# Squares of one batch's rows moved from ScalarE to GpSimd, and its expert choices moved behind the attention steps

## What was changed

Six `square` calls of ScalarE, spread over the steps of the last pair of heads, are taken out. GpSimd makes the same sums of squares once it is through with the operands of head 15: in two groups of three tiles it squares 3 x 512 elements per partition into a new buffer `SQ`, halves the width with eight additions, and writes three sums with a ninth. `SQ` lies where the operands A1 and A2 of even heads lay, and for that the operands are allocated in another order. ScalarE waits for both groups before the root. VectorE's choices of the first batch, until now in two parts at steps 0 and 3 of the last head, are made in one piece after the last head's steps, ahead of the wait for the last head's results.

```diff
--- before.py
+++ after.py
@@ -39,7 +39,7 @@
 PREPS = 5
 LAG = 3
 ONE = 1.0 + 1e-6
-SQUARES = 2 * JT
+SQUARES = JT
 ONEHOTS, SHIFTED = 24, 39
 WHY = "counts and offsets of a partition of the tokens"
 
@@ -123,10 +123,10 @@
         QK = [esb(f"QK{i}", [P, JT, 2, D]) for i in range(2)]
         V = [esb(f"V{i}", [P, JT, D]) for i in range(2)]
         VS = [esb(f"VS{i}", [P, JT, 2, D], F32R) for i in range(2)]
-        A1 = [esb(f"A1_{i}", [P, S], F32R) for i in range(2)]
-        A2 = [esb(f"A2_{i}", [D + C, S], F32R) for i in range(2)]
-        B1 = [esb(f"B1_{i}", [P, S], F32R) for i in range(2)]
-        B2 = [esb(f"B2_{i}", [D + C, S], F32R) for i in range(2)]
+        with nc.sbuf_tensor("SQ", [P, GT, DM], F32) as SQ:
+            pass
+        A1, A2, B1, B2 = zip(*((esb(f"A1_{i}", [P, S], F32R), esb(f"A2_{i}", [D + C, S], F32R),
+                                esb(f"B1_{i}", [P, S], F32R), esb(f"B2_{i}", [D + C, S], F32R)) for i in range(2)))
         PR = [esb(f"PR{i}", [P, S]) for i in range(2)]
         PTH = [esb(f"PTH{i}", [P, JT, GT * P], F32R) for i in range(2)]
         PTL = [esb(f"PTL{i}", [P, JT, GT * P], F32R) for i in range(2)]
@@ -188,7 +188,7 @@
         os_done, rs_done, xo_done, last_part = sem("os_done"), sem("rs_done"), sem("xo_done"), sem("last_part")
         raw_in = [[sem(f"raw_in{n}_{i}") for i in range(4)] for n in range(2)]
         w_high, w_low = sem("w_high"), sem("w_low")
-        tau_in, xs_scaled = sem("tau_in"), sem("xs_scaled")
+        tau_in, xs_scaled, norm_step, norms_left = sem("tau_in"), sem("xs_scaled"), sem("norm_step"), sem("norms_left")
         rows_out, picks, idx_pe, idx_ready = (sem(n) for n in ("rows_out", "picks", "idx_pe", "idx_ready"))
         first_in = [sem(f"first_in{r}") for r in range(2)]
         parts_ready, gate_pe, gate_in = sem("parts_ready"), sem("gate_pe"), sem("gate_in")
@@ -750,8 +750,8 @@
 
             def square(t):
 
-                if t:
-                    act.wait_ge(r_act, t)
+                if t > JT:
+                    act.wait_ge(r_act, t - JT)
                 nc.scalar.activation(junk[:, :].rearrange("p (h d) -> p h d", d=D), features(XO[:, t, :]), ACT.Square,
                                      accum_out=nsq[:, t:t + 1]).then_inc(r_act, 1)
 
@@ -785,12 +785,6 @@
                             prep_part(h + 2, par, i - 3)
                         if i == 4:
                             store(h, 0)
-                        if end and par == 0 and i in (0, 5):
-
-                            act.wait_ge(xo_done, GROUPS // 2)
-                            square(i // 5)
-                        if far and i < GT:
-                            square(2 + i)
 
             act.wait_ge(pool_ready, 4)
             prep_part(0, 0, 0)
@@ -817,7 +811,6 @@
             with act.Fori(1, HP - 1) as pr:
                 steps(2 * pr)
             steps(HEADS - 2, end=True)
-            square(JT - 1)
             for n, t0, t1 in ((0, 0, GT - 1), (1, GT - 1, GT)):
 
                 act.wait_ge(pv_done, GROUPS + n)
@@ -832,6 +825,7 @@
 
 
             act.wait_ge(r_act, SQUARES)
+            act.wait_ge(norms_left, 2)
             nc.scalar.activation(nrm[:, :], nsq[:, :], ACT.Sqrt).then_inc(r_act, 1)
             act.wait_ge(r_dve, SHIFTED)
             nc.scalar.activation(EX[:, :, :], LG[:, :, :], ACT.Exp).then_inc(r_act, 1)
@@ -1026,6 +1020,21 @@
                 mask_rows(g)
             if dbg is not None:
                 return
+
+            pool.wait_ge(oh_done, 3 * HEADS)
+            pool.wait_ge(s_done, JT * (HEADS - 1))
+            pool.wait_ge(xo_done, GROUPS // 2)
+            for n in range(2):
+                if n:
+                    pool.wait_ge(norms_left, n)
+                x = XO[:, GT * n:GT * n + GT, 0:GCOL].rearrange("p t (h w) -> p t h w", w=HW)[:, :, :, 0:D]
+                nc.gpsimd.tensor_tensor(SQ[:, :, :].rearrange("p t (h d) -> p t h d", d=D), x, x, ALU.mult).then_inc(norm_step, 1)
+                for m in range(1, 9):
+                    w = DM >> m
+                    pool.wait_ge(norm_step, 9 * n + m)
+                    nc.gpsimd.tensor_tensor(SQ[:, :, 0:w], SQ[:, :, 0:w], SQ[:, :, w:2 * w], ALU.add).then_inc(norm_step, 1)
+                pool.wait_ge(norm_step, 9 * n + 9)
+                nc.gpsimd.tensor_tensor(nsq[:, GT * n:GT * n + GT].unsqueeze(2), SQ[:, :, 0:1], SQ[:, :, 1:2], ALU.add).then_inc(norms_left, 1)
 
             pool.wait_ge(rows_out, 48)
             pool.wait_ge(idx_ready, 1)
@@ -1170,18 +1179,15 @@
                 parts = XO[:, t0:t0 + JT, 0:GCOL].rearrange("p t (h w) -> p t h w", w=HW)[:, :, 0:heads, D:HW]
                 follows(nc.vector.tensor_reduce(LG[:, t0:t0 + JT, :], parts.rearrange("p t h e -> p t e h"), AX.X, ALU.add))
 
-            def choices(t0, part=None):
+            def choices(t0):
 
                 ts = slice(t0, t0 + JT)
                 wide = [P, JT, E]
                 a, b_ = t12[:, 0, ts], t12[:, 1, ts]
                 lg, eq = LG[:, ts, :], EQ[:, ts, :]
-                if part != 1:
-                    follows(nc.vector.tensor_reduce(a, lg, AX.X, ALU.max))
-                    follows(nc.vector.tensor_tensor(eq, lg, a.unsqueeze(2).to_broadcast(wide), ALU.is_ge))
-                    follows(nc.vector.tensor_tensor(eq, eq, desc8.unsqueeze(1).to_broadcast(wide), ALU.mult))
-                if part == 0:
-                    return
+                follows(nc.vector.tensor_reduce(a, lg, AX.X, ALU.max))
+                follows(nc.vector.tensor_tensor(eq, lg, a.unsqueeze(2).to_broadcast(wide), ALU.is_ge))
+                follows(nc.vector.tensor_tensor(eq, eq, desc8.unsqueeze(1).to_broadcast(wide), ALU.mult))
                 follows(nc.vector.tensor_reduce(b_, eq, AX.X, ALU.max))
                 follows(nc.vector.tensor_tensor(OF[:, :, ts].rearrange("p e t -> p t e"), eq, b_.unsqueeze(2).to_broadcast(wide), ALU.is_equal))
                 follows(nc.vector.tensor_copy(OE[:, :, ts], OF[:, :, ts]))
@@ -1231,8 +1237,6 @@
                             follows(nc.vector.memset(ones_b[:, :], 1.0))
                             follows(nc.vector.memset(one96[:, :, :], 1.0))
                             follows(nc.vector.memset(table[:, :, :, :].rearrange("p r e n -> p (r e n)").bitcast(F32), 0.0))
-                        if far and i in (0, 3):
-                            choices(0, i // 3)
                         if far and i == 4:
 
                             dve.wait_ge(xo_done, GROUPS - HG)
@@ -1272,6 +1276,7 @@
             follows(nc.vector.tensor_scalar(minus_a[:, :], coef[:, 0:4], -1.0, None, ALU.mult))
             follows(nc.vector.scalar_tensor_tensor(abs_b[:, :], coef[:, 4:6], -1.0, coef[:, 4:6], ALU.mult, ALU.max))
             follows(nc.vector.memset(one[:, :], ONE))
+            choices(0)
             dve.wait_ge(rs_done, 2 * GROUPS)
             for n, t0, t1 in ((0, 0, GT - 1), (1, GT - 1, GT)):
                 dve.wait_ge(back_done, GROUPS + n)
```

## The program it belongs to

```python
mask = q_assign[:, :, :, None] == k_assign[:, :, None, :]
scores = np.where(mask, scale * np.matmul(q, k.transpose(0, 1, 3, 2)), -1000000000.0)
attn = softmax(scores)                                     # written out in the reference
x = (attn @ v).transpose(0, 2, 1, 3).reshape(B * S, H * D)  # 1536 x 512
...
xn = x / (np.linalg.norm(x, axis=-1, keepdims=True) + 1e-06)
en = expert_emb / (np.linalg.norm(expert_emb, axis=-1, keepdims=True) + 1e-06)
logits = xn @ en.T / tau
expert_idx = np.argmax(logits, axis=1)
probs = softmax(logits)
gate_w = probs[np.arange(N), expert_idx]
for e in range(E):
    mask = expert_idx == e
    out[mask] = gate_w[mask, None] * (np.maximum(x[mask] @ w1[e], 0.0) @ w2[e])
...
h = x @ w_in
P = a[0] + a[1] * h + a[2] * h * h + a[3] * h * h * h
Q = 1.0 + np.abs(b[0]) * np.abs(h) + np.abs(b[1]) * h * h
return (P / (Q + 1e-06)) @ w_out
```

## Where the time went without the edit

| what | value |
|---|---|
| time, median of 3 | 763.47 us (762.94 to 763.6) |
| the profiled execution's own time | 762.85 us |
| its span in the profile | 760.8 us |
| TensorE busy | 741.4 us, 97% |
| VectorE busy | 603.6 us, 79% |
| ScalarE busy | 463.5 us, 61% |
| GpSimd busy | 392.2 us, 52% |
| the chain that ended last | TensorE 90%, VectorE 5%, ScalarE 3% |
| from 264 to 277 us: TensorE, VectorE, ScalarE, GpSimd busy | 11.36, 11.29, 11.10, 0.00 us |
| root of the sums of squares (L835) | starts at 287.22 us |

### One profiled run, no edit

How to read it: one execution, slowest core, us unless ns; L and a number is a source line. 1 busy time by engine, 2 the same in 40 slices (tenths; PEclk the granted TensorE clock), 3 DMA queues, 4 the chain that set the end, 5 groups by cost and what they waited for, 6 DMA issues and landing times.

```text
span 760.8 us, 14447 instructions
## 1 busy us (share of the span) xinstructions
PE 741.4 (97%) x4826; PEld 665.9 (88%) x4827; DVE 603.6 (79%) x1015; ACT 463.5 (61%) x896; POOL 392.2 (52%) x347
## 2 busy tenths in 40 slices
PE   8899999999999989999999999999999999999996
PEld 4799999999999976999999999978888888888884
DVE  5788888888888978867655766799999887777775
ACT  5778878778878873222122221277778777677673
POOL 3767766776656406856544653963552332224222
PEclk9999999999999999999999999999999999999999
DMA  9511111111131038585765557420000000001001
GB/s 246 135 33 32 42 31 43 39 31 31 42 116 39 1 119 297 184 283 188 252 197 184 172 201 250 150 73 1 0 1 1 29 28 1 1 0 42 14 1 55
DMA packets 70149, 68.28 MB, mean 90 GB/s; under 512 B 31704, under 2 KB 55128, under 8 KB 70112
## 3 DMA queue, kind: packets, MB, share of 16 engines
q1 hardware_dynamic: 67104, 60.31, 25.7%
q0 software_dynamic: 2080, 7.29, 2.5%
q10 hardware_dynamic: 928, 0.23, 0.1%
HBM read 56.99 MB, written 10.83 MB: 89 GB/s over the span
## 4 chain that ended last, share of the span: by engine, by line
PE 90%; DVE 5%; ACT 3%; issue 1%; DMA 1%; POOL 0%; POOLq 0%; ACTq 0%; DVEq 0%
PE PS L596 19%; PE PS L597 19%; PE PS L598 19%; PE PS L461 8%; PE PS L435 4%; PE PS L436 4%; PE PS L420 4%; PE PS L421 4%; PE PS L402 3%; PE PS L444 2%; PE PS L394 1%; PE PS L592 1%; ACT PR L748 1%; PE PS L500 1%; ACT PTH L774 1%
## 5 line engine op out<-in xcount | busy, mean ns | idle before, releaser
L965 POOL TENSOR_SCALAR w_high<-w_raw 128x1024 fp32r<-128x1024 f32 x80 | 114.7, 1455 | 74.3 <-DMA w_raw<-in_moe_w 60.3
L1063 POOL TENSOR_TENSOR HL<-U,HH 128x512 fp32r<-128x512 f32 x47 | 62.1, 1320 | 163.1 <-ACT HH L889 163.1
L1207 DVE TENSOR_TENSOR PTL<-PS,PTH 128x384 fp32r<-128x384 f32 x192 | 98.0, 552 | 32.0 <-ACT PTH L774 31.6
L774 ACT ACTIVATE PTH<-PS 128x384 fp32r<-128x384 f32 x192 | 83.6, 489 | 42.9 <-PE PS L461 42.2
L1191 DVE TENSOR_TENSOR w_low<-w_raw,w_high 128x1024 fp32r<-128x1024 f32 x75 | 107.5, 1459 | 0.9 <-issue 0.7
L1120 DVE TENSOR_REDUCE NM<-PS 128x1 f32<-128x768 f32 x96 | 90.9, 948 | 0.0
L748 ACT ACTIVATE PR<-PS,NM 128x768 f32<-128x768 f32 x96 | 87.2, 909 | 1.5 <-DVE NM L1120 1.5
L461 PE MATMUL PS<-consts,PR 128*128 128x128 f32 x576 | 80.6, 276 | 3.5 <-ACT PR L748 3.5
L596 PE MATMUL PS<-w_high,HH 128*128 128x512 f32 x192 | 74.9, 390 | 1.3 <-POOL HL L1063 0.8
L598 PE MATMUL PS<-w_high,HL 128*128 128x512 f32 x192 | 74.7, 389 | 0.0
L596 PE MATMUL PS<-LX,w_high 128*128 128x512 f32 x192 | 74.7, 389 | 0.0
(11 more groups left out here) (223 smaller groups left out, 1945.9 us busy)
## 6 DMA issues: line engine op xcount, KB each, us to landing
w_raw<-in_moe_w SPq DMA_DIRECT2D x64, 512.0 KB, 6.6
xs<-xs_dram SPq DMA_DIRECT2D x8, 578.0 KB, 3.9
w_raw<-in_moe_w_in SPq DMA_DIRECT2D x8, 512.0 KB, 6.1
w_raw<-in_moe_w_out SPq DMA_DIRECT2D x8, 512.0 KB, 5.5
QK<-in_q SPq DMA_DIRECT2D x16, 192.0 KB, 3.1
V<-in_v SPq DMA_DIRECT2D x16, 192.0 KB, 2.4
QK<-in_k SPq DMA_DIRECT2D x15, 192.0 KB, 3.3
x_dram<-XO SPq DMA_DIRECT2D x1, 1728.0 KB, 7.3
```

The costliest lines, as they stand in the source:

```text
L774: nc.scalar.activation(PTH[grp][:, 3 * hf:3 * hf + 3, at:at + P], pt_bank[hf].rearrange("p (a q) -> p a q", a=3), ACT.Copy).then_inc(pth_d ...
L965: return nc.gpsimd.tensor_scalar(HIGH[par][:, p, :], RAW[par][:, p, :], 1.0, 0.0, ALU.mult, ALU.add)
L1063: nc.gpsimd.tensor_tensor(GL[:, s % 4, :], U[s % 2][:, :], GH[:, s % 4, :].bitcast(F32), ALU.subtract).then_inc(gl_done, 1)
L1207: nc.vector.tensor_tensor(PTL[i // GT][:, 3 * hf:3 * hf + 3, at:at + P], pt_bank[hf].rearrange("p (a q) -> p a q", a=3), PTH[i // GT][:, 3 ...
```

## Expected

TensorE is busy almost throughout; only waits in the TensorE, ScalarE and VectorE chain of the last two heads and routing count. 0.6 us gained less 0.3 lost leaves 0.3 us faster: 763.2 us, between 762.3 and 764.3.

## On the chip

New time over old: 1.0112, so slower.

The changed kernel took 773.72 us (median of four: 774.12, 764.88, 773.79 and 773.66) against 763.21 us for the kernel before beside it: ratio 1.0112, 95% interval 1.008 to 1.0145, slower by 1.1%. Three of the four executions lie near 774 us, one near the time of before. The profiled execution took 774.12 us with a span of 772.3 us, 11.5 us more than before.

The account below looks back on a forecast made before the run.

Parts of the forecast that it names:

- The square in the chain costs 0.63 us: Last head: the square at 268.61 makes the exponential late; TensorE waits 0.86 us against 0.23; removing it gains 0.63 us.
- The choices behind the last head cost 0.3 us: Before the last head's normalisation: 1.42 us of choices fill 1.15 us VectorE idle, overrun 0.27, with wait's latency 0.3 us lost.
- VectorE slowed by GpSimd, a few tenths: Smaller way to a slower result: VectorE slowed while GpSimd reads beside it, a few tenths of a microsecond; no own chance.
- GpSimd needs 19 us, ends near 277, and nobody waits for it: GpSimd's squares, additions and small operations: 19 us, from 257.9 to near 277, before the root at 287.22.
- the rival priced on the other side: GpSimd's gapped rows and twenty steps cost 1.7 times the estimate, root 2 to 3 us late: 766 us; slower-by-over-0.2% chance 0.08.

## Looking back

### Why the prediction was wrong

The prediction was 763.2 us, no measurable difference, with a range of 762.3 to 764.3. Measured: 773.72 us.

**The main cause.** At 311 us, 28 us behind the last operation that the change moved (the choices end at 283.2), one VectorE subtraction of expert 0's weights (128x1024, two inputs from on-chip memory) took 9.52 us instead of 1.21. It stood still while GpSimd made eight copies of expert 1's weights in a row. TensorE waited 7.8 us for the results behind it, and its clock, 1.00 in this stretch before, was 0.59 on average over the 5 us after, at the lower level (1.2 GHz) until 325.1 us: 1.7 us more (the 3.5 us at half speed from 321.6, where the wait ended). That is 9.5 us; by the trace the first expert's matmuls begin 1.8 us late and the span ends 11.5 us late, a difference of 9.7. With a wait that keeps the copies behind expert 0's subtractions the changed kernel took 763.93 us (ten executions, none over 764.5), with a drain of GpSimd ahead of the copies 763.16, both the same as before.

**What the change had to do with it.** Not its work: the kernel before with twenty GpSimd operations on one column each, which compute nothing and end 47 us earlier, took 772.6 us in the median, and between 772.6 and 774.1 in six runs of ten. With only the choices moved the kernel took 763.88 us, with only the operands placed anew 763.73. What goes with the standstill in all ten profiles is the gap between the last scatter and GpSimd's next operation. At 0.02 to 0.03 us (five profiles, all with more GpSimd instructions ahead of the scatters) a subtraction stood still until the run of copies was over; at 0.07 us (three, with the GpSimd stream of before) and at 2.8 us (two, with the drain) none did.

The moment at which a copy falls upon a subtraction doesn't explain it alone. It looks so at first: in four profiles with the standstill GpSimd's first operation after the scatters began 0.34 to 0.36 us behind the subtraction, in three without it 0.39 to 0.40 us. But elsewhere in these profiles a copy began 0.03 to 0.32 us behind a subtraction that had started undisturbed, fourteen times, and each time the subtraction ran through in 1.21 us and the copy waited. With only the choices moved, for example (VectorE, then GpSimd):

```profile
352.17 1.21 DVE L1188 TENSOR_TENSOR w_low<-w_raw,w_high 128x1024 fp32r<-128x1024 f32 x1
...
352.49 1.80 POOL L965 TENSOR_SCALAR w_high<-w_raw 128x1024 fp32r<-128x1024 f32 x1 [1.92 <-DMA w_raw<-in_moe_w]
```

And the same subtraction of expert 1, begun 0.08 us behind the second copy of the run both times, stood still in the changed kernel with the wait, where the copies began 0.03 us behind the last scatter, and took its turn in the changed kernel with the drain:

```profile
312.90 8.09 DVE L1199 TENSOR_TENSOR w_low<-w_raw,w_high 128x1024 fp32r<-128x1024 f32 x1 [0.32 <-POOL w_high L959]
...
314.12 2.05 DVE L1198 TENSOR_TENSOR w_low<-w_raw,w_high 128x1024 fp32r<-128x1024 f32 x1 [1.81 <-POOL w_high L959]
```

For the other four profiles a narrow band of moments isn't excluded, since no undisturbed pair elsewhere falls between 0.33 and 0.37 us. What shortens the gap by 0.04 us, and how that changes which engine gives way, isn't seen in the trace. Since the small operations do it too, it goes with the instructions' number or place in the stream, and that is as far as the runs go. One execution of each kernel was profiled; what the gap was in those that took 762 to 765 us all the same isn't known.

**Step by step.**

- "The square in the chain costs 0.63 us": right. TensorE's wait at that step fell from 0.86 to 0.24 us.
- "The choices behind the last head cost 0.3 us": right. The delay of the chain grew from 2.21 us at the last row maximum to 2.56 at the last head's rows, 0.35 us.
- "VectorE slowed by GpSimd, a few tenths": right in size for the change as it is (one cast, 0.72 us instead of 0.22, and TensorE's wait behind it 0.84 us instead of 0.33), but it should have stood in the sum. It cancels most of the gain: with 0.6 gained and 0.5 and 0.35 lost the change is 0.25 us slower up to there. With the choices left where they were, this term alone would have cost several microseconds: two operations of 0.21 us took 2.50 and 1.84 us, and that kernel took 778.25 us, standstill included.
- "GpSimd needs 19 us, ends near 277, and nobody waits for it": nobody waited, but the end (277.17) fits by luck. The work took 16.9 us (1.8 ns for a squared element instead of 2.6; the 1535 additions of a group are 1533) and began at 260.29 instead of 257.9, because the profiled execution was 2.3 us late from 35 us on.
- The step that failed: the sum ended where the change's own operations end, with the rest of the kernel taken as it was, and the rival priced on the other side was GpSimd being too slow. The rest of the kernel wasn't stable. The rows of before showed the meeting: GpSimd's first copy at 310.12 took 1.74 us instead of 1.04, and three later ones 2.01, each time with a VectorE subtraction beside it, with eight copies queued and HL parts waiting behind the subtraction. A rival "the order there falls the other way", of some 8 us (an estimate from eight copies of about 1 us), could have been priced from them. How likely it was couldn't: none of the 75 subtractions of that profile took over 3.42 us.

**The other 2 us of the profile.** The profiled execution of the changed kernel was 2.3 us late by 35 us, long before the change acts: two scalings of the cluster centres on VectorE took 0.99 us instead of 0.42 beside a GpSimd operation that began 0.26 us earlier, and TensorE's clock was 0.88, 0.69 and 0.57 in the stretches 8 to 12, 12 to 16 and 28 to 32 us (1.00 before). In the profile of the changed kernel with the drain none of these low stretches is there, and its median is that of before; so it is scatter between executions and no part of the verdict.

**Beside the Trainium skill.** The Trainium skill, SBUF — State Buffer, section "SBUF: two separate sides", says that a VectorE operation with two SBUF inputs (SBUF is the on-chip memory) and a GpSimd operation that reads SBUF share a port pair under an exclusive lock, and that whichever starts first has it for its whole instruction while the other blocks. In the kernel before the trace agrees: the copy that began second took 0.7 us longer. In the changed kernel it doesn't: the subtraction began 0.35 us first and didn't get through, and it was passed over at the seven boundaries between the eight copies. Whether the start that the profile shows is the moment at which an engine takes the ports, no run tells.

### What to carry to other kernels

When GpSimd and VectorE both work through queues on on-chip memory, read how long each operation takes beside the other: a time of 1.74 or 2.01 us for what takes 1.04 alone is a warning that the two meet there. In this kernel a run of eight GpSimd operations held up one VectorE operation until the run was over. If something urgent stands behind that operation, put the run behind it with a wait; here one wait made 773.7 us into 763.9, although another subtraction, which nobody waited for, still stood still. And price a change of GpSimd's stream not only by its work, but by what its later operations might fall upon; runs that fall into two clusters (here 764.9 and 773.7) are the sign.

### What the runs showed of the hardware that was not expected

- A 128x1024 subtraction on VectorE took 8.09 to 9.68 us in five kernels, each time until GpSimd's run of 1.04 us copies had ended; it takes 1.21 alone and mostly 2.05 when the two take turns (3.42 at most in the kernel before).
- The standstill came in the five profiles in which GpSimd's next operation began 0.02 to 0.03 us behind the last scatter, and in none of the five with 0.07 or 2.8 us. The moment of the copy against the subtraction doesn't separate them: copies that began 0.03 to 0.32 us behind an undisturbed subtraction waited for it, fourteen times.
- Tiny VectorE operations aren't spared: two of 128x48 (0.21 us each) took 2.50 and 1.84 us beside GpSimd's operations of 128x1536 and 128x768.
- GpSimd squared 1536 elements a partition in 2.75 us, 1.8 ns each, although they lie in rows of 64 with gaps; an estimate by its 128x384 subtraction (1.00 us) gave 2.6 ns. The squares read one tensor twice, the subtraction two.
- A drain of GpSimd right behind the scatters put 2.8 us between the last one and the next operation (0.02 to 0.07 without).
